# Attention rows left unnormalised, with two sets of queries and keys, and their inverse sums multiplied in ahead of the FFN

**Profile.** How to read it: one execution, slowest core, us unless ns; L and a number is a source line. 1 busy time by engine, 2 the same in 40 slices (tenths; PEclk the granted TensorE clock), 3 DMA queues, 4 the chain that set the end, 5 groups by cost and what they waited for, 6 DMA issues and landing times.

```text
span 1080.2 us, 21853 instructions
## 1 busy us (share of the span) xinstructions
PE 1019.3 (94%) x6809; PEld 876.4 (81%) x6810; DVE 544.3 (50%) x1423; ACT 333.7 (31%) x621; POOL 402.6 (37%) x410
## 2 busy tenths in 40 slices
PE   3999999999999999999999999999399999999994
PEld 2887888878888989889899898898378888888883
DVE  3999999999995443433334424333322222323321
ACT  2666666666661111111111111211022222222220
POOL 5546355454522020020110301002677675757540
PEclk9999999999999999999999999999699999999998
DMA  7575656566425250030300300003798778787610
GB/s 218 189 240 158 201 182 202 173 192 218 149 68 148 61 155 1 5 84 1 87 2 0 87 0 18 12 1 117 264 399 311 276 243 286 244 276 255 209 47 20
DMA packets 60929, 156.53 MB, mean 145 GB/s; under 512 B 10590, under 2 KB 22878, under 8 KB 56800
## 3 DMA queue, kind: packets, MB, share of 16 engines
q1 hardware_dynamic: 34688, 74.51, 21.8%
q0 software_dynamic: 23184, 76.05, 21.5%
q10 hardware_dynamic: 3024, 5.53, 1.5%
HBM read 139.78 MB, written 17.59 MB: 146 GB/s over the span
## 4 chain that ended last, share of the span: by engine, by line
PE 81%; DVE 10%; DMA 3%; issue 2%; POOL 1%; ACT 1%; SPq 0%; DVEq 0%; POOLq 0%
PE psum L720 19%; PE psum L728 17%; PE psum L872 12%; PE psum L852 11%; PE psum L622 7%; PE psum L669 5%; PE psum L633 4%; DVE rowmax_sb L1036 4%; DVE prob L1047 4%; PE psum L862 2%; PE psum L647 1%; PE psum L787 1%; DVE thr L1041 1%; PE psum L841 1%; DMA khi<-qk 1%
## 5 line engine op out<-in xcount | busy, mean ns | idle before, releaser
L543 POOL TENSOR_TENSOR w_sb<-w_raw,w_sb 128x1024 f32 (+1 forms) x64 | 151.0, 2386 | 85.4 <-DMA w_sb<-w_experts 84.6
L1125 DVE TENSOR_TENSOR g<-psum,tanh 128x384 f32<-128x384 f32 x96 | 53.4, 557 | 232.4 <-ACT tanh L937 232.1
L903 ACT ACTIVATE prob<-psum,thr 128x576 f32<-128x576 f32 x144 | 106.8, 742 | 125.9 <-DVE thr L1041 125.9
L937 ACT ACTIVATE tanh<-psum 128x384 f32<-128x384 f32 x96 | 47.2, 492 | 292.0 <-PE psum L720 292.0
L720 PE MATMUL psum<-x_hi,win_hi 128*128 128x384 f32 x384 | 132.5, 345 | 0.9 <-DVE g L1125 0.9
L519 POOL DMA_INDIRECT routed<-rows,slot x18 | 19.2, 1066 | 295.9 <-DVE slot L1195 292.3
L720 PE MATMUL psum<-x_hi,win_lo 128*128 128x384 f32 x384 | 129.2, 336 | 0.0
L720 PE MATMUL psum<-x_lo,win_hi 128*128 128x384 f32 x384 | 128.9, 336 | 0.0
L622 PE MATMUL psum<-klo,qst 128*128 128x288 f32 x320 | 104.1, 342 | 26.3 <-POOLq L462 16.0
L852 PE MATMUL psum<-w_sb,xt_hi 128*128 x368 | 119.1, 405 | 2.3 <-DVE xt_lo L1271 2.3
L1036 DVE TENSOR_REDUCE rowmax_sb<-psum 128x1 f32<-128x576 f32 x144 | 108.7, 755 | 22.1 <-PE psum L622 22.1
(11 more groups left out here) (149 smaller groups left out, 1811.7 us busy)
## 6 DMA issues: line engine op xcount, KB each, us to landing
w_raw<-w_experts SPq DMA_DIRECT2D x64, 512.0 KB, 4.9
w_sb<-w_experts POOLq DMA_DIRECT2D x32, 1024.0 KB, 8.7
raw<-qk SPq DMA_DIRECT2D x16, 640.0 KB, 5.4
khi<-qk POOLq DMA_DIRECT2D x16, 640.0 KB, 5.4
qst<-qk POOLq DMA_DIRECT2D x16, 576.0 KB, 4.4
xr<-routed ACTq DMA_DIRECT2D x21, 257.0 KB, 5.7
raw<-qk SPq DMA_DIRECT2D x16, 288.0 KB, 4.1
x_t<-xpair SPq DMA_DIRECT2D x16, 288.0 KB, 2.2
```

What stands on the lines that cost most here:

```text
L543: pool.tensor_tensor(w_sb[:, columns(o + EW, CH)], raw_part[:, n * CH:n * CH + CH], w_sb[:, columns(o, CH)], ALU.subtract).then_inc(wlo_re ...
L903: act.activation(two(prob[g % 3][:, a * SEQ:a * SEQ + SEQ]), score[a], ACT.Exp, bias=thr[:, a, 1:2], scale=SCALE).then_inc(exp_ready, 1)
L1125: dve.tensor_tensor(g_sb[f % 2][:, :], hps[f % 2], tanh_sb[f % 2][:, :], ALU.subtract).then_inc(g_ready, 1)
```

**Old kernel.**

| | before |
|---|---|
| time, median of 3 runs (lowest to highest) | 1081.89 us (1081.21 to 1085.22) |
| the profiled execution: its own time, its span | 1081.77 us, 1080.2 us |
| TensorE matmuls busy | 1019.3 us, 94% |
| VectorE busy | 544.3 us, 50% |
| ScalarE busy | 333.7 us, 31% |
| GpSimd busy | 402.6 us, 37% |
| chain that ended last | TensorE 81%, VectorE 10%, DMA 3% |

**Reference program.**

```python
def _attn_ref(q, k, v, tau):                     # q, k, v: 4 x 8 heads x 576 x 64, tau 0.02
    scores = scale * np.matmul(q, k.transpose(0, 1, 3, 2))
    thresh = np.max(scores, axis=-1, keepdims=True) - tau
    scores = np.where(scores >= thresh, scores, -1000000000.0)
    scores = scores - np.max(scores, axis=-1, keepdims=True)
    attn = np.exp(scores)
    attn = attn / (np.sum(attn, axis=-1, keepdims=True) + 1e-09)
    return np.matmul(attn, v).astype(np.float32)
...
def _moe_ref(x, w_in, w_out):                    # x: 2304 tokens x 512, w_in 512 x 2048
    h = x @ w_in
    g = h - np.tanh(h)
    return (g @ w_out).astype(np.float32)
...
    # _moe2_ref: argmax of x @ w_gate picks one of 8 experts per token;
    # out = gate probability * sigmoid gate * (relu(x @ w1[e]) @ w2[e])
```

**Change tried.** The product with the values leaves PSUM as it is, by a ScalarE copy; VectorE no longer multiplies it, and no longer inverts sums per group. The row sums of an iteration are gathered in one tile, get their epsilon, are transposed once by TensorE, inverted once by VectorE, and stored to DRAM. The FFN loads the inverses with its tokens, spread over the partitions of each head, GpSimd multiplies tokens by them and ScalarE rounds the product to its high part (for the first block GpSimd does both). The scale of the scores moves into the queries, and one threshold operation serves both tiles of a group. The order on TensorE becomes both score tiles, then nine transposes of the group before, then the product with the values of the group before that; on VectorE both maxima, one threshold, both masks. Queries and keys have two sets of buffers, probabilities two instead of three, and loops are unrolled over two iterations. Half of the output weights' high part is loaded after attention instead of during it. In the diff, removed lines are left out where the whole function that they belong to is printed above.

```diff
-def build(nc, qk, v_main, v_tail, tau, w_in, w_out, w_gates, w_experts, out):
+def build(nc, qk, q_packed, v_main, v_tail, tau, w_in, w_out, w_gates, w_experts, out):
...
     ITERS = PAIRS // 2
+    assert ITERS % 2 == 0 and q_packed.shape[2] == SEQ
     GROUPS = 2 * NK + 1
...
     x_dram = nc.dram_tensor("x_t", [BATCHES, PER_BATCH, P, SEQ], f32, kind="Internal").ap()
+    inverse_dram = nc.dram_tensor("inverse", [BATCHES, PER_BATCH, 2, SEQ], f32, kind="Internal").ap()
...
         vm = [sb1(f"vm{s}", [P, 2, NK, HD]) for s in range(2)]
         vt = [sb1(f"vt{s}", [P, 2, 2, HD]) for s in range(2)]
+        prob = [sb1(f"prob{r}", [P, 2 * SEQ]) for r in range(2)]
+        probt = [sb1(f"probt{r}", [P, 2 * SEQ]) for r in range(2)]
         xpair = [sb1(f"xpair{s}", [P, SEQ]) for s in range(2)]
         win_raw = [sb1(f"win_raw{s}", [P, WCH]) for s in range(2)]
+        klo = [[sb1(f"klo{b}{s}", [P, 2, KW], f32r) for s in range(2)] for b in range(2)]
+        khi = [[sb1(f"khi{b}{s}", [P, 2, KW], f32r) for s in range(2)] for b in range(2)]
+        raw = [sb1(f"raw{s}", [P, SEQ + 2 * KW]) for s in range(2)]
+        qst = [[sb1(f"qst{b}{s}", [P, 2 * SEQ + TAIL], f32r) for s in range(2)] for b in range(2)]
+        negmax = sb1("negmax", [P, 2, 2])
+        thr = sb1("thr", [P, 2])
+        rowsum = sb1("rowsum", [P, TILES * ITERS])
+        sum_eps, rinv = sb1("sum_eps", [P, P]), sb1("rinv", [P, P])
         first.close()
...
+        def scratch(j, o, n, last):
+            return yt[j][0:1, :, :].rearrange("p c n -> p (c n)")[:, o:o + n * last].rearrange("p (n e) -> p n e", e=last)
...
+        pt_all, ot = psum[:, 4:7, :].rearrange("p b n -> p (b n)"), psum[:, 7, :]
+        UNIT = (slice(0, NK * P), slice(NK * P, 2 * SEQ))
+        turned_sums = psum[:, 0, BANK - P:BANK]
+        assert HALF <= BANK - P and SCALE == 2.0 ** -3
...
+        def by_head(q):
+            return bass.AP(q[:, :].tensor, q[:, :].offset, [q[:, :].ap[0], [SEQ + TAIL, 2], [1, SEQ]])
+        def low_rows(a):
+            return slice(HD - a * HD, P - a * HD)
+        def q_low(b, s, a):
+            return qst[b][s][low_rows(a), a * (SEQ + TAIL):a * (SEQ + TAIL) + SEQ]
         def load_rows(engine, i, s):
...
+        def load_x(engine, k):
+            s = k % 2
             for n in range(2):
                 t = k % 3 * TB + n * (TB // 2)
+                batch, at, into = k // 3 * 2 + t // SEQ, slice(t % SEQ, t % SEQ + TB // 2), slice(n * (TB // 2), (n + 1) * (TB // 2))
+                engine.dma_start(x_lo[s].bitcast(f32)[:, :, into],
+                                 x_dram[batch].rearrange("c p n -> p c n")[:, :, at]).then_inc(x_loaded[s], 16)
+                for a in range(2):
+                    engine.dma_start(x_hi[s].bitcast(f32)[a * HD:a * HD + HD, :, into],
+                                     inverse_dram[batch, :, a, at].unsqueeze(0).to_broadcast([HD, DC, TB // 2])).then_inc(x_loaded[s], 16)
...
         @block.sync
         def _(sp):
             def load_qk(s, p):
+                sp.dma_start(raw[s][:, SEQ:], qk[p][:, 2 * SEQ:]).then_inc(raw_loaded[s], 16)
+                sp.dma_start(raw[s][:, 0:SEQ], q_packed[p]).then_inc(raw_loaded[s], 16)
...
             load_qk(1, 1)
             load_v(1, 1)
+            sp.wait_ge(qkhi_loaded[1], QK_PARTS)
             for s in range(2):
                 load_win(s, s)
             sp.dma_start(wg[:, :, :], w_gates.rearrange("p (c n) -> p c n", n=2 * E)).then_inc(wg_loaded, 16)
+            for s in range(2):
+                sp.wait_ge(qklo_ready[s], 2)
...
                         sp.wait_ge(winlo_ready, 2 * it + s + 1)
                         load_win(s, 2 * it + 2 + s)
+                    if second_next:
+                        sp.wait_ge(qklo_ready[s], 2 * it + 4)
+                        load_qk(s, 2 * it + 4 + s)
                 for s in range(2):
+                    if s == 1 and not more:
+                        sp.wait_ge(scores_ready, TILES * ITERS)
+                        for f in range(2):
+                            sp.dma_start(wout_raw[f], w_out[:, f * D:f * D + D]).then_inc(woutraw_loaded[f], 16)
...
                     if more:
                         sp.wait_ge(pv_ready, done)
                         load_v(s, 2 * it + 2 + s)
+                    sp.wait_ge(out_copied, done)
                     sp.dma_start(x_pairs[2 * it + s], xpair[s][:, :]).then_inc(x_stored[s], 16)
+                sp.wait_ge(rinv_ready, it + 1)
+                for s in range(2):
+                    o = s * 2 * (NK + 1)
+                    sp.dma_start(inverses[2 * it + s][:, 0:NK * P].rearrange("a (g n) -> g a n", n=P), rinv[o:o + 2 * NK, :]).then_inc(rinv_stored, 16)
+                    sp.dma_start(inverses[2 * it + s][:, NK * P:SEQ], rinv[2 * NK + s:2 * NK + s + 1, :].rearrange("p (a n) -> p a n", a=2)).then_inc(rinv_stored, 16)
+            inverses = inverse_dram.rearrange("b c a n -> (b c) a n")
             x_pairs = x_dram.rearrange("b c p n -> (b c) p n")
...
+                    pool.wait_ge(scores_ready, TILES * (it - 2) + 2 * LAST_OF_PAIR[s] + (1 if s == 0 else 2))
+                pool.dma_start(khi[b][s][:, :, :], qk[p][:, 2 * SEQ:].rearrange("d (a n) -> d a n", n=KW)).then_inc(qkhi_loaded[s], 16)
+                pool.dma_start(by_head(qst[b][s]), qk[p][:, 0:2 * SEQ].rearrange("d (a n) -> d a n", a=2)).then_inc(qkhi_loaded[s], 16)
...
+            def split_qk(it, s, b):
                 pool.wait_ge(raw_loaded[s], 32 * it + 32)
+                pool.wait_ge(qkhi_loaded[s], QK_PARTS * it + QK_PARTS)
                 for a in range(2):
+                    last = pool.tensor_tensor(klo[b][s][:, a, :], raw[s][:, SEQ + a * KW:SEQ + a * KW + KW], khi[b][s][:, a, :], ALU.subtract)
                 last.then_inc(qklo_ready[s], 1)
+                pool.wait_ge(qklo_ready[s], 2 * it + 1)
+                n = 4 * it + 2 * s - 2
                 for a in range(2):
+                    if a == 1:
+                        pool.wait_ge(qlow_ready, n + 1)
+                    pool.tensor_tensor(q_low(b, s, a), raw[s][low_rows(a), 0:SEQ], q_low(b, s, a), ALU.subtract).then_inc(qlow_ready, 1)
+                pool.wait_ge(step_const, PHASE1_CONST)
+                pool.wait_ge(qlow_ready, n + 2)
+                pool.sem_inc(scale_step, 1)
+                pool.tensor_scalar(by_head(qst[b][s]), by_head(qst[b][s]), SCALE, None, ALU.mult).then_inc(qklo_ready[s], 1)
...
+            def next_iteration(it, b):
+                load_qk_hi(it + 1, 0, b)
                 load_w_hi(it)
+                load_qk_hi(it + 1, 1, b)
                 for s in range(2):
                     split_win(it, s)
...
+            def prepare_x(k):
+                s = k % 2
+                pool.wait_ge(x_loaded[s], 16 * X_PARTS * (k // 2 + 1))
                 for c in range(DC):
+                    n = DC * k + c
+                    x = win_raw[c % 2][:, 0:TB] if k == 0 else x_sb[c % 2][:, :]
+                    wait(pool, x_split, n - 1)
+                    pool.tensor_tensor(x, x_lo[s].bitcast(f32)[:, c, :], x_hi[s].bitcast(f32)[:, c, :], ALU.mult).then_inc(x_scaled, 1)
+                    if k == 0:
+                        pool.wait_ge(x_scaled, n + 1)
+                        pool.tensor_copy(x_hi[s][:, c, :], x).then_inc(xhi_ready, 1)
+                    pool.wait_ge(xhi_ready, n + 1)
+                    pool.tensor_tensor(x_lo[s][:, c, :], x, x_hi[s][:, c, :], ALU.subtract).then_inc(x_split, 1)
...
+            pool.dma_start(wout_hi[1][:, :], w_out[:, FC * D // 2:]).then_inc(wouthi_rest, 16)
...
+            def scores(it, g, a, b):
                 s, head, t = tiles(g)[a]
                 n = TILES * it + 2 * g + a
                 if (g, a) in ((0, 0), (NK, 1)):
                     pe.wait_ge(qklo_ready[s], 2 * it + 2)
-                    pe.wait_ge(qkhi_loaded[s], 32 * it + 32)
+                    pe.wait_ge(qkhi_loaded[s], QK_PARTS * it + QK_PARTS)
                 wait(pe, prob_ready, n - 1)
                 heads = [0, 1] if head is None else [head]
                 for half in range(2):
                     o = half * HALF + (TAIL if a == 0 else 0)
-                    terms = [(h, k) for h in heads for k in (klo[s], khi[s])]
+                    terms = [(h, k) for h in heads for k in (klo[b][s], khi[b][s])]
                     for j, (h, k) in enumerate(terms):
-                        last = pe.matmul(score[a][:, half, :], q_stationary(s, h, t), k[:, h, o:o + HALF],
+                        last = pe.matmul(score[a][:, half, :], q_stationary(b, s, h, t), k[:, h, o:o + HALF],
                                          start=j == 0, stop=j == len(terms) - 1)
+                if (g, a) == SUMS_AT and not (isinstance(it, int) and it == 0):
+                    pe.wait_ge(eps_ready, it)
+                    last = pe.transpose(turned_sums, sum_eps[:, :], ident[:, :])
                 last.then_inc(scores_ready, 1)
-            def transposes(it, g, a):
```

(162 more changed lines are left out.)

320 lines of the change are left out of this document (107 added, 213 removed).

**Outcome.** Change in run time: -0.99%.

The changed kernel takes 1072.2 us (median of 4 runs, 1070.66 to 1073.48), the kernel before 1082.39 us (1081.21 to 1085.22): ratio 0.9901, 95% interval 0.9877 to 0.9926. It is faster by 1%, about a quarter of what was forecast, and outside the range.

What follows compares the result with a forecast made beforehand. Attention, with VectorE and TensorE nearly full, was taken as the bound: 37 us saved over 72 groups, about 1 at the start, some 2 possibly lost to queries, nothing in the FFN; forecast 1045 us, range 1030 to 1064.

Steps and rivals of the forecast that it cites:

- 72 groups save 72 x 0.51 = 37 us: In attention, a group falls from 4.26 us to 3.75 on average, saving 37 us over 72 groups.
- the ring of maxima, threshold, masks and scores: In attention, two maxima, threshold, two masks and the next group's scores, with hand-overs between engines, take about 3.65 us.
- TensorE at 3.5 us: In attention, TensorE's own work per group comes to about 3.5 us without the products with the inverses.
- the second pair of queries may hold up the first two iterations by some 2 us: At attention's start, the second pair of queries, now also scaled by GpSimd, may cost some 2 us.
- the FFN is TensorE's alone, so I count nothing there: In the FFN, new token work on GpSimd and ScalarE has half a block of slack; no gain or loss counted.
- The start: At the kernel's start, splitting the first queries on other engines saves about 1 us.
- the direction: Whole kernel: faster with chance 0.88, within half a per cent 0.05, slower 0.07.
- Run-time addresses of the masks: In attention, they might stretch every group as much as removed work shortened it; about 1095 us, slower given 0.07.
- the rings that the sum had been about: In attention, per-group cycles after the change: about 3.65 us through VectorE and about 3.5 for TensorE.

**Why it got faster by so little.**

**The cause of the gain.** The kernel is faster because a group of attention no longer has TensorE's products with the inverses and VectorE's multiplication, sum and inverse (0.59 us together). With both put back on unused data the changed kernel takes 1087.74 us, 15.5 us more than the changed kernel's 1072.2 and 0.36% more than the kernel before. With TensorE's alone back it takes 1082.01 us, with VectorE's alone 1079.24. Each is worth about 0.1 us a group, far below its own duration. TensorE's two products, 0.37 us before, lengthened its sequence by only 0.2 us where they were put back. VectorE idled 0.55 us a group in the changed kernel and 0.35 with its three operations back, so most of them fitted into time in which it waited. The rest of the change does gain in attention (an iteration takes 38.3 us before and 36.9 with the work put back), 8 x 1.4 = 11 us in all; but two loads in worse places cost more than that: moving one of them takes 11.7 us off the changed kernel, moving the other 7.7.

**The step "72 groups save 72 x 0.51 = 37 us" was mis-sized.** It put the average group at 3.75 us instead of 4.26. The price of an ordinary group was right: 3.54 to 3.78 us from mask to mask, forecast 3.65 for the ring of maxima, threshold, masks and scores; and the fifth group of each iteration, with twice the score products, took 4.54. What the step left out is the work that moved from each group to once an iteration. In two of nine groups the new sum with epsilon and the new inverse of 18 x 128 elements stand in VectorE's ring, ahead of the maxima. The inverse makes its group about 1.0 us longer (4.5 to 4.7 us), and the sum between nothing and 1.2 us (3.5 to 4.7 us), as it takes 0.17 to 1.53. An iteration went from 38.3 to 35.1 us, where nine groups at 3.75 would be 33.8, so eight save 8 x 3.2 = 25 us and not 37. VectorE and GpSimd in the timeline of the changed kernel (start, duration):

```profile
238.16 3.07 POOL L436 TENSOR_TENSOR klo<-raw,khi 128x640 fp32r<-128x640 f32 x2
238.25 0.82 DVE L1120 SCALAR_TENSOR_TENSOR prob<-psum,thr,prob 128x576 f32<-128x576 f32 x1 [0.24 <-ACT prob L940]
...
239.74 1.53 DVE L1126 TENSOR_SCALAR sum_eps<-rowsum 128x18 f32 x1
...
242.99 0.82 DVE L1120 SCALAR_TENSOR_TENSOR prob<-psum,thr,prob 128x576 f32<-128x576 f32 x1 [0.22 <-DVE thr L1111]
...
244.91 0.95 DVE L1131 RECIPROCAL rinv<-psum 18x128 f32<-18x128 f32 x1 [0.36 <-PE psum L671]
...
247.55 0.82 DVE L1120 SCALAR_TENSOR_TENSOR prob<-psum,thr,prob 128x576 f32<-128x576 f32 x1 [0.23 <-ACT prob L940]
```

From mask to mask it is 4.74 us over the sum and 4.56 over the inverse, where ordinary groups take 3.54 to 3.78.

In part the 3.65 us was met by luck. It was VectorE's ring that was to take so long, with TensorE at 3.5 us behind it. In the changed kernel's ordinary groups the chain that ended last stays on TensorE (without a break from 145 to 165 us); through VectorE and ScalarE it runs in the groups with the sum and the inverse.

**The step "the second pair of queries may hold up the first two iterations by some 2 us" named the wrong load and a fifth of its price.** Queries came in time. The values of the second iteration came 9.1 us late, because SyncE issues its loads in order and the reload of queries and keys, which waits for GpSimd, had been put ahead of them. The second iteration took 45.1 us instead of 35.1. With the values and the first store moved ahead of that reload the kernel took 1060.55 us, 11.7 us less: the wait was gone, and with it the stretch at a lower clock behind it (granted clock 1.00 instead of 0.90 from 27 to 77 us).

**The step "the FFN is TensorE's alone, so I count nothing there" was wrong in its first block.** The token work does stay hidden: blocks pass at the same pace as before (71.5 us from one block's gate products to the next's, before and after). But half of the output weights, 2 MB, is now loaded when attention ends, together with the chunks that the first products need. The third chunk landed after 10.6 us, TensorE stood 5.7 us, and the clock fell behind it (0.92 from 300 to 345 us, 1.00 with the load held back); the block lost 6.9 us. With that load held back until later the kernel took 1064.53 us, 7.7 us less.

**What was right.** The start (1.2 us gained, 1 forecast), and the direction. Run-time addresses of the masks, feared to stretch every group, cost little: with fixed ones four of nine groups are 0.09 us shorter. With both loads put in better places, and fixed addresses for the row sums, the kernel took 1053.89 us, ratio 0.9715, inside the forecast range: 18 of the 27 us that were missing from the forecast lay in the two loads, and not in the rings that the sum had been about. Open: the 3.1 us lost behind the FFN in the profiled execution, with the experts; and what brings the 1.4 us an iteration that remain with the products, the multiplication, the sum and the inverse put back. A candidate is the thresholds, two of 0.325 us on average before and one of 0.16 after, which no run put back; the other is the new arrangement (order, copies, buffers).

**What to carry to other kernels.**

When work moves from every step to once in many, price the one step that then holds it, and look at what it waits for there. When a change deepens buffering or moves a load, read the order of each DMA-issuing queue as a program: what stands behind every wait in it, and who needs that first. If two engines take turns, removing work from either is worth a fraction of its duration, and an addition of idle work of the same size measures that fraction. Put back all that was removed, or say what was not; and time the addition where it stands, since the same operations can cost less there than where they were.

**What the runs showed of the hardware.**

A VectorE operation on SBUF can take as long as the GpSimd instruction that is under way. The sum with epsilon, 18 columns, took 0.17 us where GpSimd idled and 1.53 us in the rows above, until the second of GpSimd's two subtractions (238.16 + 3.07 = 241.23 us) was over (239.74 + 1.53 = 241.27). Two places in the timeline of the kernel with the earlier values, both with a register's address:

```profile
88.19 3.13 POOL L448 TENSOR_SCALAR qst<-qst 128x1152 fp32r<-128x1152 f32 x1 [0.20 <-POOL qst L444]
...
88.60 2.75 DVE L1127 TENSOR_SCALAR sum_eps<-rowsum 128x18 f32 x1
...
195.13 0.17 DVE L1127 TENSOR_SCALAR sum_eps<-rowsum 128x18 f32 x1
...
198.68 1.42 POOL L463 TENSOR_TENSOR win_lo<-win_raw,win_hi 128x256 f32 x2 [7.93 <-DMA win_hi<-w_in]
```

At 88.60 us it ended with GpSimd's scaling (88.60 + 2.75 = 91.35, 88.19 + 3.13 = 91.32 us); at 195.13 us GpSimd was waiting for a DMA, and it took 0.17 us. The Trainium skill, "SBUF — State Buffer", section "SBUF: two separate sides", says that VectorE and GpSimd share one pair of SBUF ports as an exclusive lock that the first to start holds for its whole instruction, and that on VectorE's side this concerns operations in a two-port mode or with two SBUF inputs; the trace agrees in the ends, which lie within 0.04 us, and does not show which mode an operation ran in. So an operation of 0.17 us on the ring has a price that depends on where GpSimd's long instructions happen to lie, and moving a load in another queue changed it: the iteration with the 2.75 us took 37.1 us, the later ones 34.5 to 34.8.

The kernel before paid for the same thing in its thresholds, which read two tiles of constants. All 32 of the 144 that took more than 0.3 us ended within 0.03 us of the end of a GpSimd subtraction. One of them in the timeline:

```profile
158.95 1.55 POOL L395 TENSOR_TENSOR qst<-raw,qst 64x288 fp32r<-64x288 f32 x2
...
159.76 0.76 DVE L1041 SCALAR_TENSOR_TENSOR thr<-cmul,rowmax_sb,cadd 128x2 f32<-128x2 f32 x1
```

They end at 160.50 and 160.52 us. In the changed kernel the threshold is a reduction of one tile, and none of its 72 took more than 0.16 us, beside the same kind of work on GpSimd. All this was read from traces; no run took GpSimd's work away.
